# Query blocks built on chip instead of loaded, and second weights loaded in runs of eight rows

## The chip, the cores and the metric

The kernel runs on one core of a Trainium2 chip. The metric is the device time of one execution in microseconds (us). The kernel before took 828.49 us, the median of three runs (824.98, 828.49 and 830.10).

## The reference

Three parts follow each other. The first is a gated recurrence with 4 batches, 8 heads, 768 positions and head size 40:

```
C = f_stab * C + i_stab * outer(v_t, k_t)      # per head, 40 x 40
n = f_stab * n + i_stab * k_t
y_t = sigmoid(o_t) * (C @ q_t) / max(|n . q_t|, 1)
```

Its output is 3072 tokens of 320 numbers. A top-1 mixture of eight experts follows (`relu(x @ w1[e]) @ w2[e]`, with w1 320 x 1024 and w2 1024 x 320), and then a dense layer pair with 2048 hidden units (leaky ReLU, slope 0.01). In both products the hidden units are summed over, so their order is free as long as the columns of the first weights and the rows of the second are ordered alike.

## The kernel before, in words

**Recurrence.** It is computed in 24 steps: 6 chunks of 128 positions times 4 batches. A step has three groups g = 0, 1, 2 of 3, 3 and 2 heads. For a group TensorE makes the exponents of the decay (`exponents`, L1429 and L1431), the scores (`scores`, L1439), the products with the values of the group before (`values`, L1465), the product with the carried state (`from_state`, L1449) and the update of the state (`to_state`, L1457). ScalarE takes the exponential of the decay (L787) and copies the products out of PSUM (`inner`, L759). VectorE multiplies scores and decay (`weigh`, L1039, which `values` waits for), adds the part that comes from the state (`combine`, L1048), and advances the state (`advance`, L1060). At g = 0 it makes the denominator (L1069, L1072), at g = 2 it copies the logits of the step before last (`top`, L1077).

One matmul makes the scores of three heads. Its stationary operand is the keys of the group (120 rows: 3 heads times 40), and its moving operand is a block-diagonal query `qbd` of 120 rows by 3 blocks of 128 positions: block j holds the query of head j in rows 40j to 40j+39 and zeros elsewhere. In the kernel before, GpSimd clears the four `qbd` buffers once, and for each step SyncE's queue loads the three blocks by three DMAs (`load_q`, L339). The same query also arrives without the zeros in the first half of `qk`, by the DMA of `load_k` (L345), since `from_state` reads it. There are four input buffers, and the inputs of step st+2 are issued in `reload` of step st, in program order on SyncE's queue: query blocks, `qk`, keys by rows (L347), two decay vectors (L361, L363), values (L351), the output gate (L355), then for some steps the load or store of a weight unit, and last the store of an output tile (L410). TensorE starts a step when the one semaphore `in_landed` of its buffer has counted all eight of its input DMAs.

**Weights.** Each of ten units (eight experts and two halves of the dense layers) has five parts: k = 0, 1, 2 of the first weights and k = 3, 4 of the second. A unit is loaded in fp32 (`load_A`, L311 and L314; `load_B`, L320; in the expert stage by `load_unit` on ScalarE's queue), squared and summed by ScalarE (`square`, L728) to find a scale, then split in two fp16 halves: ScalarE writes the high half (`high`, L743) and VectorE the low half (`low`, L1032). This work is put between the work of the recurrence by tables that are written out by hand: `SQUARES`, `HIGHS` and `LOWS` give for a pair (step, place) the unit and the part. Places 0, 1 and 2 are the groups; 3 and 4 stand behind the last group. Units 2, 3, 0 and 1 are split in steps 5 to 22. Their twelve low parts with k below 3 stand at (5,2), (6,0), (6,2), (9,2), (10,2), (11,2), (14,2), (15,2), (16,2), (19,2), (20,2) and (21,2), their squares at place 1 in steps 6, 7, 8, 12, 13, 17, 18 and 23. After the steps of `SUMS_AT` (4, 8, 13 and 18) TensorE sums the squares of a unit, and waits for `top` before it.

The second weights are laid out in `slotB` as eight chunks of 128 rows: hidden unit 128n + p stands in partition p, chunk n. Chunk n of the first weights (columns 128n to 128n+127) makes the matching hidden units.

**Experts and dense layers.** After a routing stage come 31 pairs of a token tile and an expert (`h_product`, L1571; `y_product`, L1605), and then 24 tiles through the dense layers. The remaining six units are split beside them.

Of the kernel before, what the change touches and what calls it, by code (L numbers as in the profile page):

```python
# [64 lines left out]
def build(nc, qkT, k_in, v_in, o_in, ig, fg, wg_in, wA, wB, out):  # L65
    ctx = ExitStack()
    with ctx:
# [104 lines left out]
        o_landed = [sem(f"o_landed{i}") for i in range(NBUF)]  # L172
        in_landed = [sem(f"in_landed{i}") for i in range(NBUF)]
# [117 lines left out]

        def row_of(eng, x):

            if x >= NE:
                return x
            if x < NS:
                return (x - 2) % NE
            return eng.value_load(tab_ord[0:1, x:x + 1], min_val=0, max_val=NE - 3)
# [3 lines left out]
        def _(sp):  # L302
# [13 lines left out]
            def load_B(x):  # L316

                h = x % 2
                r = row_of(sp, x)
                sp.dma_start(stB[h].rearrange("p (n d) -> p n d", n=NF),  # L320
                             wB[ds(r, 1)].rearrange("a (n p) d -> p (a n) d", p=P)).then_inc(stgB_landed[h], 16)
# [11 lines left out]
            def load_q(c, b):  # L333

                i = buf(c, b)
                for j in range(GH):
                    n = sum(heads(g) > j for g in range(NG))
                    r = slice(j * D, (j + 1) * D)
                    sp.dma_start(qbd[i][r, j, 0:n, :],  # L339
                                 qkT[ds(c * B + b, 1), j, :, 0, 0:n, :].rearrange("a d g t -> (a d) g t")  # L340
                                 ).then_inc(in_landed[i], 16)

            def load_k(c, b):
                i = buf(c, b)
                sp.dma_start(qk[i][0:GH * D].rearrange("r n g t -> r (n g t)"),  # L345
                             qkT[ds(c * B + b, 1)].rearrange("a j d n g t -> (a j d) (n g t)")).then_inc(in_landed[i], 16)
                sp.dma_start(kn[i][:, :], k_in[ds(c * B + b, 1)].rearrange("a s d -> (a s) d")).then_inc(in_landed[i], 16)  # L347
# [18 lines left out]
            for b in range(2):  # L366
                load_k(0, b)
                sp.wait_ge(set_done, SETS[b])
                load_q(0, b)
                load_v(0, b)  # L370
# [3 lines left out]
            for b in range(2, B):  # L374
                load_k(0, b)
                sp.wait_ge(set_done, SETS[b])
                load_q(0, b)
                load_v(0, b)
                load_e(0, b)
                if b == 2:  # L380
                    load_A(2)
                load_o(0, b)
# [37 lines left out]
            def reload(c, b, st):  # L420
# [6 lines left out]
                if inputs:  # L427
                    sp.wait_ge(u_done, NG * (st - 1))
                    load_q(c2, b2)
# [49 lines left out]
        def _(pool):  # L479
# [8 lines left out]
            for i in range(2):  # L488
                g.memset(qbd[i][:, :, :, :], 0.0).then_inc(set_done, 1)
                g.memset(vv[i][:, :], 1.0).then_inc(set_done, 1)  # L490
                g.memset(emov[i][:, :].bitcast(F32), TWO_ONES).then_inc(set_done, 1)
# [21 lines left out]
            def late_set(i):  # L513

                g.memset(qbd[i][:, :, :, :], 0.0).then_inc(set_done, 1)
# [152 lines left out]
        def _(act):  # L668
# [18 lines left out]

            act.wait_ge(gate_chain, GATE_FIRST)
# [4 lines left out]
            act.copy(wgc[:, 0, :, :].rearrange("p k r -> p (k r)"), psT[:, 0:2 * BH]).then_inc(wgc_done, 1)  # L693
            act.wait_ge(set_done, SETS[1])
            act.wait_ge(gate_chain, GATE_SETS)
            act.wait_ge(parts_stored, 16)
            for b in range(2):
                act.dma_start(emov[b][0:3, :].rearrange("r (h t) -> r h t", h=H),
                              d_parts[0:3, b * H:(b + 1) * H, 0:P]).then_inc(in_landed[b], 16)
                act.dma_start(esta[b][3:6, :].rearrange("r (h t) -> r h t", h=H),  # L700
                              d_parts[3:6, b * H:(b + 1) * H, 0:P]).then_inc(in_landed[b], 16)

# [27 lines left out]
            def high(x, k):  # L730
# [5 lines left out]
                if k < 3:  # L736
                    o_ = slotA[SLOT[x]][:, k * FE:(k + 1) * FE]
# [41 lines left out]
            def step(c, b, st):  # L779
                for g in range(NG):  # L780
# [7 lines left out]
                    if u:  # L788
                        inner(u - 1)
                    job(st, g)  # L790
# [33 lines left out]
            def load_unit(x):  # L824
# [7 lines left out]
                for n in range(2):  # L832
                    act.dma_start(stA[h][n * KR:(n + 1) * KR, 2 * FE:3 * FE], m[2 * P:DM, :]).then_inc(stgA_landed[h], 16)
                act.dma_start(stB[h].rearrange("p (n d) -> p n d", n=NF),
                              wB[ds(r, 1)].rearrange("a (n p) d -> p (a n) d", p=P)).then_inc(stgB_landed[h], 16)
# [97 lines left out]
        def _(dve):  # L933
# [37 lines left out]
            assert n[0] == GATE_SETS, n[0]  # L971
            link(v.memset(gr0[:, P:S], 1.0))
# [42 lines left out]
            def low(y, k):  # L1015
# [4 lines left out]
                if k < 2:  # L1020
                    o_, h_ = slotA[t][:, (3 + k) * FE:(4 + k) * FE], slotA[t][:, k * FE:(k + 1) * FE]
                elif k == 2:
                    o_ = h_ = slotA[t][KR:P, 2 * FE:3 * FE]
                    x = x[KR:P, :]
# [60 lines left out]
            def step(c, b, st):  # L1085
                for g in range(NG):
# [10 lines left out]
                    advance(u, c, b, g)  # L1097
                    if g == 2 and st in SUMS_AT:
                        scale(SUMS_AT[st])
# [307 lines left out]
        def _(pe):  # L1407
# [98 lines left out]
            def step(c, b, st):  # L1506
                f = buf(c, b)
                pe.wait_ge(in_landed[f], landed(c, b))
                for g in range(NG):
                    u = st * NG + g  # L1510
                    i = (b * NG + g) % 2
                    exponents(u, g, f, i)
                    scores(u, g, f, i)
# [232 lines left out]
SETS = (3, 6, 11, 16)  # L1746
# [14 lines left out]
IN_PER_STEP = 16 * 8  # L1761
# [87 lines left out]

def landed(c, b):  # L1850
# [37 lines left out]
```

## Time and profile before

| | |
|---|---|
| median of three runs | 828.49 us |
| the profiled execution | 831.2 us |
| its span, first to last instruction | 829.4 us |
| mean granted TensorE clock | 0.972 |
| busy: TensorE, VectorE, ScalarE, GpSimd | 747.2, 501.5, 401.8, 171.1 us |
| bytes moved by DMA | 99.79 MB |

The profile is of one execution. Busy time is the time in which an engine executes an instruction. "PEld" is the loading of the stationary operand, which overlaps the matmuls (PE). A row of a timeline has the start, the duration, the engine, the line of the kernel, what is written and what is read, and in brackets how long the engine had been idle before and what ended it. An average hides the stages: the recurrence runs from 14.85 to 201.9 us, the experts to about 486 us, the dense layers to the end.

### The profile page before, as it was taken

To read this page: it belongs to the slowest core of one execution; us is meant where nothing else is said; L and a number is where in the kernel's file an instruction comes from. 1 tells how busy PE (TensorE), PEld (TensorE's weight loads), DVE (VectorE), ACT (ScalarE), POOL (GpSimd) and SP (SyncE) were. 2 spreads that over 40 slices of the span, in tenths; PEclk is the share of its full clock that TensorE was granted. 3 is DMA by queue.
4 is the path that set the end of the run, shared out by engine and by line. 5 is a ranking of instruction groups with operands and counts; after the bars stand their busy time and mean duration, and the time that the engine had idled before them with its cause. 6 is when DMAs were issued, how large, how long until landed. Compare 5 with 4: busy or idle time off the path is not lost.

```text
span 829.4 us, 17847 instructions
## 1 busy us (share of the span) xinstructions
PE 747.2 (90%) x6435; PEld 554.3 (67%) x6436; DVE 501.5 (60%) x1325; ACT 401.8 (48%) x785; POOL 171.1 (21%) x263
## 2 busy tenths in 40 slices
PE   2988989998269799999999989999999999999994
PEld 1777878887158688888888856555555555555552
DVE  7557767777766646765476766555455455554441
ACT  2656565757625456655654324343343443433432
POOL 6245655656041111111110000020010100100101
PEclk9999999999599999999999999999999999999998
DMA  6879998991062984497540000000000000000000
GB/s 163 236 188 284 304 313 283 289 281 41 0 203 92 361 305 177 143 348 284 155 153 3 2 2 1 1 33 1 1 32 2 32 0 0 32 0 1 32 1 32
DMA packets 44607, 99.79 MB, mean 120 GB/s; under 512 B 7823, under 2 KB 33423, under 8 KB 41967
## 3 DMA queue, kind: packets, MB, share of 16 engines
q1 hardware_dynamic: 35106, 67.65, 26.7%
q10 hardware_dynamic: 6780, 22.10, 7.8%
q0 software_dynamic: 2640, 9.01, 3.2%
q8 instruction: 46, 0.75, 0.4%
q14 instruction: 35, 0.28, 0.1%
HBM read 74.85 MB, written 23.89 MB: 119 GB/s over the span
## 4 chain that ended last, share of the span: by engine, by line
PE 82%; DVE 6%; issue 4%; DMA 3%; SPq 2%; ACT 1%; POOL 0%; DVEq 0%; ACTq 0%
PE bank L1571 33%; PE bank L1705 19%; PE bank L1605 11%; PE bank L1439 4%; PE bank L1465 4%; PE bank L1488 2%; PE bank L1449 2%; PE bank L1457 1%; PE bank L1561 1%; DMA vv<-v_in 1%; PE bank L1429 1%; PE bank L1431 1%; PE bank L1478 1%; PE bank L1682 1%; DMA slot<-v_in 1%
## 5 line engine op out<-in xcount | busy, mean ns | idle before, releaser
L1571 PE MATMUL bank<-stage,slot 128*128 128x512 f16 x768 | 181.1, 379 | 0.0
L1705 PE MATMUL bank<-slot,dec 128*128 128x320 f16 x768 | 159.1, 299 | 0.0
L1571 PE MATMUL bank<-qbd,slot 128*128 128x128 f16 x1984 | 119.1, 222 | 13.6 <-issue 10.1
L1571 PEld LDWEIGHTS bank<-qbd,slot 128*128 128x128 f16 x1984 | 115.1, 99 | 16.7 <-issue 16.3
L1571 PEld LDWEIGHTS bank<-stage,slot 128*128 128x128 f16 x768 | 75.1, 98 | 74.3 <-DVE stage L1371 0.2
L1375 DVE TENSOR_TENSOR qk<-stage,dec 128x512 f16<-128x512 f32 x96 | 66.5, 692 | 84.5 <-ACT dec L911 84.5
L1705 PE MATMUL bank<-slot,qk 128*128 128x320 f16 x384 | 114.8, 299 | 0.0
L911 ACT CAST dec<-stage 128x512 f16<-128x512 f32 x96 | 59.5, 620 | 102.4 <-PE bank L1705 71.2
L1371 DVE TENSOR_TENSOR stage<-bank,stage 128x512 f32<-128x512 f32 x96 | 66.3, 690 | 67.7 <-ACT stage L905 63.8
L1705 PEld LDWEIGHTS bank<-slot,dec 128*128 128x128 f16 x768 | 75.1, 98 | 44.3 <-DVE qk L1375 0.2
L905 ACT ACTIVATE stage<-bank 128x512 f32<-128x512 f32 x96 | 57.3, 597 | 95.7 <-PE bank L1571 94.7
L1605 PE MATMUL bank<-slot,emov 128*128 128x320 f16 x496 | 102.0, 299 | 1.8 <-issue 1.0
L660 POOL DMA_INDIRECT out<-stage,tok_i x24 | 23.7, 986 | 370.7 <-ACT stage L922 366.7
L852 ACT ACTIVATE emov<-bank 128x512 f16<-128x512 f32 x62 | 36.9, 597 | 90.7 <-PE bank L1571 87.9
L1605 PE MATMUL bank<-slot,esta 128*128 128x320 f16 x248 | 74.1, 299 | 0.4 <-issue 0.4
L1032 DVE SCALAR_TENSOR_TENSOR slot<-stage,wsc,slot 128x1024 f16<-128x1024 f32 (+2 forms) x50 | 69.4, 1398 | 0.4
L1274 DVE SCALAR_TENSOR_TENSOR esta<-bank,emov 128x512 f16<-128x512 f32 x62 | 42.4, 690 | 41.7 <-ACT emov L852 40.9
L1605 PEld LDWEIGHTS bank<-slot,emov 128*128 128x128 f16 x496 | 47.0, 98 | 19.6 <-issue 3.1
L743 ACT ACTIVATE slot<-stage,wsc 128x1024 f16<-128x1024 f32 (+1 forms) x50 | 59.8, 1228 | 0.0
L1039 DVE TENSOR_TENSOR dec<-bank,dec 128x384 f32<-128x384 f32 (+1 forms) x72 | 36.7, 510 | 27.4 <-ACT dec L787 20.1
L1705 PEld LDWEIGHTS bank<-slot,qk 128*128 128x128 f16 x384 | 37.6, 98 | 14.6
L1048 DVE SCALAR_TENSOR_TENSOR num<-bank,wgc,num 128x41 f32<-128x41 f32 x160 | 32.0, 252 | 20.5 <-ACT num L759 20.1
(264 smaller groups left out, 1145.8 us busy)
## 6 DMA issues: line engine op xcount, KB each, us to landing
slot<-d_w SPq DMA_DIRECT2D x12, 1280.0 KB, 6.9
d_w<-slot ACTq DMA_DIRECT2D x4, 2560.0 KB, 10.2
stage<-wB SPq DMA_DIRECT2D x6, 1280.0 KB, 12.2
stage<-wA SPq DMA_DIRECT2D x6, 1024.0 KB
d_w<-slot SPq DMA_DIRECT2D x4, 1280.0 KB, 9.9
stage<-wB ACTq DMA_DIRECT2D x4, 1280.0 KB, 15.0
qk<-qkT SPq DMA_DIRECT2D x12, 360.0 KB
slot<-qkT SPq DMA_DIRECT2D x12, 360.0 KB
```

The costliest lines, as they stand in the source:

```text
L743: a.activation(o_, t, ACT.Copy, scale=sc).then_inc(hi_done, 1)
L852: a.activation(hh[i][:, q * 512:(q + 1) * 512], bank[2 * i + q][:, :], ACT.Relu).then_inc(m_hh, 1)
L905: a.activation(ft[f % 2], bank[f % 2][:, :], ACT.Copy, scale=0.01).then_inc(f_t, 1)
L911: a.copy(fhi[f % 2], fgl[f % 2]).then_inc(f_hi, 1)
L1032: v.scalar_tensor_tensor(o_, x, sc, h_, ALU.mult, ALU.subtract).then_inc(lo_done, 1)
L1039: v.tensor_tensor(dec[i][:, 0:w], psS[i][:, 0:w], dec[i][:, 0:w], ALU.mult).then_inc(p_done, 1)
L1274: v.scalar_tensor_tensor(hl[i][:, q * 512:(q + 1) * 512], bank[2 * i + q][:, :], 0.0, hh[i][:, q * 512:(q + 1) * 512], ALU.max, ALU.subtra ...
L1371: v.tensor_tensor(fgl[f % 2], bank[f % 2][:, :], ft[f % 2], ALU.max).then_inc(f_g, 1)
L1375: v.tensor_tensor(flo[f % 2], fgl[f % 2], fhi[f % 2], ALU.subtract).then_inc(f_lo, 1)
L1571: ins = t_.matmul(pf, a[:, col:col + P], x(k), start=(q == 0), stop=(q == len(ops) - 1))
L1605: ins = t_.matmul(bank[4 + i][:, 0:DM], x[i][:, f * P:(f + 1) * P], slotB[s][:, c0:c0 + DM], start=(f == 0 and q == 0), stop=(f == NF - 1 ...
L1705: ins = t_.matmul(bank[4 + q][:, 0:DM], x[f % 2][:, q * P:(q + 1) * P], slotB[2 + f // NF][:, c0:c0 + DM], start=(f == 0 and z == 0), stop ...
```

## The change

Three things change.

1. `load_q` and the clearing of `qbd` go. The whole block-diagonal operand is made on chip from the query in `qk`: ScalarE makes blocks 0 and 1, VectorE block 2, each as the query times a column of `bdm`, a table of ones and zeros that says which rows belong to which head. This is done one step ahead, at group 2 in steps 1 to 3 and at group 1 from step 4 on. `qk` gets a semaphore of its own, `qk_landed`, for which both engines wait, and TensorE waits for both builders before the first scores of a step.
2. The second weights are loaded so that a partition holds eight rows that follow each other in memory (hidden units 8p to 8p+7), one run of 10,240 bytes instead of eight of 1,280.
3. To match, `high` and `low` read the columns of the first weights at a stride of eight fp32 numbers (32 bytes) for k below 3; what they write is contiguous as before.

```diff
-            def load_q(c, b):
-                i = buf(c, b)
-                for j in range(GH):
-                    n = sum(heads(g) > j for g in range(NG))
-                    r = slice(j * D, (j + 1) * D)
-                    sp.dma_start(qbd[i][r, j, 0:n, :],
-                                 qkT[ds(c * B + b, 1), j, :, 0, 0:n, :].rearrange("a d g t -> (a d) g t")
-                                 ).then_inc(in_landed[i], 16)
...
-                             wB[ds(r, 1)].rearrange("a (n p) d -> p (a n) d", p=P)).then_inc(stgB_landed[h], 16)
+                             wB[ds(r, 1)].rearrange("a (p n) d -> p (a n) d", p=P)).then_inc(stgB_landed[h], 16)
...
+        def by_chunk(t):
+            return t.rearrange("p (n q) -> p n q", n=NF)
+        def by_unit(t):
+            return t.rearrange("p (q n) -> p n q", n=NF)
...
+            def query(st):                                   # ScalarE
+                i = st % NBUF
+                if st < 2:
+                    act.wait_ge(const_done, CONSTS)
+                if st >= NBUF:
+                    act.wait_ge(s_done, NG * (st - NBUF + 1))
+                act.wait_ge(qk_landed[i], 16 * (st // NBUF + 1))
+                for j in range(GH - 1):
+                    ins = a.activation(qbd[i][0:GH * D, j, :, :], qs[i][0:GH * D, :, :], ACT.Copy,
+                                       scale=bdm[0:GH * D, j * D1:j * D1 + 1])
+                ins.then_inc(qa_built, 1)
...
                 if k < 3:
-                    o_ = slotA[SLOT[x]][:, k * FE:(k + 1) * FE]
+                    o_ = by_chunk(slotA[SLOT[x]][:, k * FE:(k + 1) * FE])
+                    t = by_unit(t)
...
                     if u:
                         inner(u - 1)
+                    if g == query_at(st) and 1 <= st < NST - 1:
+                        query(st + 1)
                     job(st, g)
...
+            def query(st):                                   # VectorE, the same waits
+                j = GH - 1
+                v.tensor_scalar(qbd[i][0:GH * D, j, 0:NG - 1, :], qs[i][0:GH * D, 0:NG - 1, :],
+                                bdm[0:GH * D, j * D1:j * D1 + 1], None, ALU.mult).then_inc(qv_built, 1)
+            query(0)
+            query(1)
...
                     advance(u, c, b, g)
+                    if g == query_at(st) and 1 <= st < NST - 1:
+                        query(st + 1)
...
                     exponents(u, g, f, i)
+                    if g == 0:
+                        pe.wait_ge(qa_built, st + 1)
+                        pe.wait_ge(qv_built, st + 1)
                     scores(u, g, f, i)
...
+def query_at(st):
+    return 2 if st < 4 else 1
```

On VectorE `query(0)` and `query(1)` stand behind the clearing of `esta` and ahead of the scans of the gates; on ScalarE they stand on either side of the issue of the first decay loads.

## Rows read from the trace of the kernel before

**Rows 1.** Windows by stage: length, busy per engine (instructions), granted clock, DMA share, GB/s.

```profile
14.85:201.90 187.05, 170.72 (x1393) 149.01 (x1393) 130.56 (x440) 115.78 (x289) 100.32 (x169) 0.97 0.86 251
...
232.70:486.00 253.30, 232.81 (x2947) 200.84 (x2947) 165.61 (x409) 132.19 (x234) 31.33 (x32) 0.99 0.52 181
```

**Rows 2.** Timeline of TensorE: the four steps (5, 6, 12, 13) that began late.

```profile
54.52 0.23 PE L1429 MATMUL bank<-emov,esta 128*128 128x128 bf16 x1 [1.30 <-DMA vv<-v_in]
64.32 0.23 PE L1429 MATMUL bank<-slot 128*128 128x128 bf16 x1 [2.74 <-DMA slot<-v_in]
...
109.45 0.23 PE L1429 MATMUL bank<-emov,esta 128*128 128x128 bf16 x1 [0.83 <-DMA vv<-v_in]
119.03 0.23 PE L1429 MATMUL bank<-emov,esta 128*128 128x128 bf16 x1 [2.55 <-DMA vv<-v_in]
```

**Rows 3.** Windows of steps 6, 13 and 16, from one turn (L1478) to the next.

```profile
65.37:73.88 8.51, 8.51 (x61) 7.55 (x60) 5.95 (x19) 5.14 (x14) 5.50 (x18) 0.80 0.92 295
...
120.08:130.89 10.81, 9.04 (x62) 7.71 (x61) 5.57 (x26) 6.47 (x14) 4.42 (x9) 0.84 0.92 305
...
144.63:151.49 6.86, 6.86 (x60) 6.12 (x60) 5.17 (x19) 4.02 (x11) 3.54 (x7) 1.00 1.07 333
```

**Rows 4.** Chain of waits, 105 to 125 us: start, duration, what.

```profile
109.90 9.09 DMA vv<-v_in
```

**Rows 5.** Timeline of SyncE's queue: the three issues of one step's query blocks.

```profile
111.24 1.14 SPq L339 DMA_DIRECT2D slot<-qkT  x3
```

**Rows 6.** DMA queues, 371 to 374 us, a second-weight load alone: packets, MB, share.

```profile
q10 hardware_dynamic: 619, 0.77, 76.3%
```

**Rows 7.** DMA queues, 273 to 283 us, the read of `d_w` in 10,240-byte rows.

```profile
q1 hardware_dynamic: 142, 1.29, 30.9%
```

**Rows 8.** Groups of VectorE by shape: `low`, a strided reduction, a contiguous one.

```profile
L1032 DVE SCALAR_TENSOR_TENSOR slot<-stage,wsc,slot 128x1024 f16<-128x1024 f32 x20 | 26.0, 1310 | 0.0
...
L1168 DVE TENSOR_REDUCE own<-qbd 128x24 f32<-128x192 f32 x1 | 0.6, 626 | 0.0
...
L1144 DVE TENSOR_REDUCE qbd<-qbd 128x24 f32<-128x192 f32 x1 | 0.4, 353 | 0.0
```

**Rows 9.** Groups of ScalarE by shape: a six-element strided copy, a contiguous copy.

```profile
L674 ACT COPY wlr<-zero 128x72 f32<-128x72 f32 x1 | 0.2, 245 | 0.0
...
L709 ACT COPY gnl<-xreg 32x6 f32<-32x6 f32 x1 | 0.2, 199 | 0.0
```

**Rows 10.** Timeline of VectorE in step 16: `low`, `weigh` of group 0, `combine` of group 1, next `low`.

```profile
144.43 1.37 DVE L1032 SCALAR_TENSOR_TENSOR slot<-stage,wsc,slot 128x1024 f16<-128x1024 f32 x1
145.73 0.54 DVE L1039 TENSOR_TENSOR dec<-bank,dec 128x384 f32<-128x384 f32 x1
...
150.49 0.59 DVE L1048 SCALAR_TENSOR_TENSOR num<-bank,wgc,num 128x41 f32<-128x41 f32 x3 [1.08 <-ACT num L759]
151.40 1.28 DVE L1032 SCALAR_TENSOR_TENSOR slot<-stage,wsc,slot 64x1024 f16<-64x1024 f32 x1
```

**Rows 11.** Timeline of TensorE and ScalarE in step 16: `values` of group 0, `inner` of group 1.

```profile
146.88 0.81 PE L1465 MATMUL bank<-vv,dec 128*128 128x96 f32 x6
...
150.20 0.26 ACT L759 COPY num<-bank 128x123 f32<-128x123 f32 x1 [1.41 <-PE bank L1465]
```

**Rows 12.** Groups of ScalarE: copies with a scale from SBUF, and a square.

```profile
L867 ACT ACTIVATE qk<-num,sxs 128x320 f32<-128x320 f32 x16 | 8.9, 553 | 15.5 <-DVE sxs L1264 15.5
...
L868 ACT ACTIVATE qk<-num,sxs 128x64 f32<-128x64 f32 x16 | 5.3, 334 | 0.0
```

**Rows 13.** Groups of VectorE: multiplications by a scalar, SBUF to SBUF, fp32.

```profile
L1353 DVE TENSOR_SCALAR qk<-xreg,sxt 128x320 f32<-128x320 f32 x8 | 3.1, 387 | 0.3
...
L1354 DVE TENSOR_SCALAR qk<-xreg,sxt 128x64 f32<-128x64 f32 x8 | 2.0, 250 | 0.0
```

**Rows 14.** Timeline at the start: the first `values` of TensorE.

```profile
19.90 0.91 PE L1465 MATMUL bank<-vv,dec 128*128 128x96 f32 x6 [1.14 <-DVE dec L1039]
```

**Rows 15.** Groups of ScalarE: the square of a part.

```profile
L728 ACT ACTIVATE slot<-stage 128x1024 bf16<-128x1024 f32 x15 | 15.9, 1063 | 0.0
```

More of the change, by code:

```diff
@@ L172, in build @@
         o_landed = [sem(f"o_landed{i}") for i in range(NBUF)]
+        qk_landed = [sem(f"qk_landed{i}") for i in range(NBUF)]
+        qa_built, qv_built = sem("qa_built"), sem("qv_built")
         in_landed = [sem(f"in_landed{i}") for i in range(NBUF)]
@@ L345, in load_k @@
                 sp.dma_start(qk[i][0:GH * D].rearrange("r n g t -> r (n g t)"),
-                             qkT[ds(c * B + b, 1)].rearrange("a j d n g t -> (a j d) (n g t)")).then_inc(in_landed[i], 16)
+                             qkT[ds(c * B + b, 1)].rearrange("a j d n g t -> (a j d) (n g t)")).then_inc(qk_landed[i], 16)
                 sp.dma_start(kn[i][:, :], k_in[ds(c * B + b, 1)].rearrange("a s d -> (a s) d")).then_inc(in_landed[i], 16)
@@ L368, in _ @@
                 sp.wait_ge(set_done, SETS[b])
-                load_q(0, b)
                 load_v(0, b)
@@ L376, in _ @@
                 sp.wait_ge(set_done, SETS[b])
-                load_q(0, b)
                 load_v(0, b)
@@ L428, in reload @@
                     sp.wait_ge(u_done, NG * (st - 1))
-                    load_q(c2, b2)
                     load_k(c2, b2)
@@ L488, in _ @@
             for i in range(2):
-                g.memset(qbd[i][:, :, :, :], 0.0).then_inc(set_done, 1)
                 g.memset(vv[i][:, :], 1.0).then_inc(set_done, 1)
@@ L513, in late_set @@
             def late_set(i):
-                g.memset(qbd[i][:, :, :, :], 0.0).then_inc(set_done, 1)
                 g.memset(vv[i][:, H * D1:VW], 1.0).then_inc(set_done, 1)
@@ L834, in load_unit @@
                 act.dma_start(stB[h].rearrange("p (n d) -> p n d", n=NF),
-                              wB[ds(r, 1)].rearrange("a (n p) d -> p (a n) d", p=P)).then_inc(stgB_landed[h], 16)
+                              wB[ds(r, 1)].rearrange("a (p n) d -> p (a n) d", p=P)).then_inc(stgB_landed[h], 16)
             def store_unit(x):
@@ L971, in _ @@
             assert n[0] == GATE_SETS, n[0]
+            def query(st):
+                i = st % NBUF
+                if st < 2:
+                    dve.wait_ge(const_done, CONSTS)
+                if st >= NBUF:
+                    dve.wait_ge(s_done, NG * (st - NBUF + 1))
+                dve.wait_ge(qk_landed[i], 16 * (st // NBUF + 1))
+                j = GH - 1
+                v.tensor_scalar(qbd[i][0:GH * D, j, 0:NG - 1, :], qs[i][0:GH * D, 0:NG - 1, :],
+                                bdm[0:GH * D, j * D1:j * D1 + 1], None, ALU.mult).then_inc(qv_built, 1)
+            query(0)
+            query(1)
             link(v.memset(gr0[:, P:S], 1.0))
@@ L1020, in low @@
                 if k < 2:
-                    o_, h_ = slotA[t][:, (3 + k) * FE:(4 + k) * FE], slotA[t][:, k * FE:(k + 1) * FE]
+                    o_, h_ = (by_chunk(slotA[t][:, n_ * FE:(n_ + 1) * FE]) for n_ in (3 + k, k))
+                    x = by_unit(x)
                 elif k == 2:
-                    o_ = h_ = slotA[t][KR:P, 2 * FE:3 * FE]
-                    x = x[KR:P, :]
+                    o_ = h_ = by_chunk(slotA[t][KR:P, 2 * FE:3 * FE])
+                    x = by_unit(x[KR:P, :])
                 else:
@@ L1745 @@
 LATE = 1 + 5 + 5
-SETS = (3, 6, 11, 16)
+SETS = (2, 4, 8, 12)
 TWO_ONES = 1.0019378662109375
@@ L1760 @@
 TURN = 2
-IN_PER_STEP = 16 * 8
+IN_PER_STEP = 16 * 4
 HALF_ROW, BIG_ROW = -(P / 2 - 0.25), P * 1.5 * 2.0 ** 23
```

## The prediction

> **What bounds the kernel now.** I read the windows by stage first. The recurrence takes 187.05 us, and TensorE is busy in 170.72 of them; VectorE is busy 130.56 (70%), ScalarE 115.78, and the DMA engines 86% of the time [rows 1]. A change that takes bytes from the DMA engines and puts work on ScalarE and VectorE trades a nearly full resource for two that have room on average, so I looked next at what TensorE's 16 us of idleness wait for. The timeline of TensorE has four steps that began late because an input had not landed: 1.30, 2.74, 0.83 and 2.55 us, 7.4 us together [rows 2]. Behind two of them the granted clock of the step is down, 0.80 over 8.51 us and 0.84 over 10.81 us [rows 3]: the engine had been idle, came back at 1.2 GHz for a while, and lost about 0.20 x 8.51 + 0.16 x 10.81 = 3.4 us. So late inputs cost some 10.9 us. An undisturbed step takes 6.86 us with TensorE never idle, and VectorE busy 5.17 and ScalarE 4.02 [rows 3]. The other stages matter less: in the expert stage TensorE is busy 232.81 of 253.30 us and VectorE 65% [rows 1].
>
> **Part 1, transfers removed.** The chain of waits shows that the values of step 13 were issued at 109.90 and landed 9.09 us later [rows 4]: a queue of bytes ahead of them. The change takes from this queue a query load per step and makes the second-weight load cheaper. A second-weight load moved 0.77 MB in 76.3% of 3.0 us, so its 1.31 MB cost 3.9 us of all 16 engines [rows 6]; 1.29 MB in 10,240-byte rows cost 30.9% of 10 us, 3.1 us [rows 7]. So the longer runs save 0.8 us per load. A packet of 1,280 bytes costs 2.29 us x 16 / 619 = 59 ns, and a query load is 120 rows, so 0.44 us of 16 engines, or up to twice that if its rows do not spread evenly. In the 30 us ahead of step 13 lie three or four query loads and one second-weight load: 2 to 3.5 us. SyncE's queue also gets 1.14 us per step back [rows 5]. That covers the 0.83 and 2.55 us. Steps 5 and 6 hang on a chain of SyncE's queue (the late gates are stored, then twelve small loads are issued) that the change shortens by two query issues and some queueing. I take the 1.30 us as gone, the 2.74 as 1.2, and half of step 6's clock loss as kept (0.8). Gain: 10.9 - 2.0 = 8.9 us. Bounds: 3 us if only half the queueing goes, 11 if all waits go.
>
> The Trainium skill, "DMA: Bandwidth & Descriptors", Specifications, gives 512 bytes as the least transfer for line rate; by it 1,280-byte rows are at line rate already and the longer runs would save nothing, 0.8 us less before step 13. The two measured prices do not agree with that (3.9 against 3.1 us), and I go by them.
>
> **Part 2, the query on ScalarE and VectorE.** A copy with a per-partition scale takes 553 ns at 320 elements and 334 at 64, 0.855 ns per element [rows 12], so 608 at 384 and about 1.1 us for two that overlap a little. VectorE's block takes 250 + 192 x 0.535 = 353 ns [rows 13]. Where they lie:
> - The start: VectorE makes two blocks ahead of its scans, 0.7 us, and TensorE's first `values` already wait for VectorE (1.14 us) [rows 14]. On the path: +0.7.
> - Group 1 on VectorE: `combine` of group 1 is preceded by 1.08 us of idleness [rows 10], so 0.35 us there is hidden.
> - Group 1 on ScalarE: before `inner` of group 1 it is idle 1.41 us [rows 11], so 1.1 us is hidden, unless a square stands at the same place. A square takes 1.06 us and a read of its sum behind it [rows 15]. Then `inner` comes about 0.5 us late and takes `combine` and the end of VectorE's step with it. That is so in steps 6, 7, 8, 12, 13, 17 and 18, seven times; I charge six, since step 6 is absorbed by its late start. +3.0 (bounds 0 and 5).
> - GpSimd's clearings go; TensorE's first wait is for the decay loads and not for them: 0.
> - The new waits. `query(st+1)` stands some 4.5 us ahead of the step that needs it, and behind it on ScalarE are the exponential of group 2 and `inner`, on VectorE `weigh` of group 2. `values` of group 2 need these about 1.3 us into the next step, so `qk` must have landed about 0.6 us before that step begins. The rest of the inputs lands 1.5 us or so behind `qk` and is needed when the step begins, which is as strict. 0 in the sum; the first rival prices it.
>
> **Part 3, strided reads.** The trace has no weight split at a stride. The nearest row on VectorE: a reduction of 192 numbers read at a stride of 96 bytes takes 626 ns, and the same contiguous 353 [rows 8]: 1.42 ns more per element. A contiguous `low` of 1,024 takes 1.31 us [rows 8]; with that price it takes 2.77. Ends: +0 (32 bytes may be free) and +1.46. I take +1.4, since both strides leave the neighbour unread each time.
>
> What it costs is read from step 16 [rows 10, 11]. `low` began at 144.43, `weigh` of group 0 could begin at 145.73 and ended at 146.27, and `values` began at 146.88. So there are 0.6 us of room, and 1.4 more on `low` makes `values` 0.8 late. Does it come back later in the step? `values` of group 0 to the copy of group 1's products took TensorE from 146.88 to 150.20; then `inner`, `combine` and the rest up to the next `low` took until 151.40; then 2.7 of `low` and 0.54 of `weigh`: 151.4 + 2.7 + 0.55 = 154.7, or 7.8 us from `values` to `values` where TensorE needs 6.86. So 0.95 us per step in which a `low` with k below 3 stands at place 2. There are eleven, and the one at (5,2) hides under what is left of step 6's late start: 10 x 0.95 = 9.5, and 0.5 for the one at (6,0). +10.0 (bounds 0 and 12).
>
> ScalarE's `high` reads at the same stride. The only strided row there is six elements: 199 ns, where 245 - 66 x 0.855 = 189 would be contiguous [rows 9, 12], 1.7 ns per element if it means anything. With 1.4 us more on a `high`, group 1's decay comes 0.6 us late against steps as they are, but TensorE is by then late itself; I charge 0.1 per step, +1.1 (0 to 4).
>
> The Trainium skill, "Advanced Engine Details and Errata", SBUF Cachelines, says that SBUF has lines of 16 bytes, that a read needs two hits in a line for full speed, and that every access to another line is penalised; it gives no number. Its rule would put ScalarE beside VectorE; with the full 1.4 us there the sum would be some 3 us higher. VectorE's two reductions agree with it.
>
> In the expert stage VectorE gets 18 longer parts and ScalarE 15. VectorE is idle 35% of it [rows 1]; only where two such parts fall in one pair (the last ones) do I see it late: +0.7 (0 to 4).
>
> **Sum.** -8.9 + 0.7 + 3.0 + 10.0 + 1.1 + 0.7 = +6.6 us. The profiled execution took 831.2 us (span 829.4), 2.7 above the median, so 837.8 in its own time and 835 against the median of 828.5.
>
> **Rivals.**
> - **The wait comes back on ScalarE (slower).** At steps 6, 12 and 13 the queue of bytes is long, and `query` asks for `qk` 4.5 us ahead of the step. Where a square follows it (step 12, whose query is step 13's), `qk` must be there 2.1 us ahead of the step and not 0.6, as the square's 1.3 us also stand before the exponential. If `qk` lands later than that, ScalarE and VectorE stand still, TensorE starves, and its clock falls as before. It decides from about 1.5 us less relief than I reckoned. For it: landing took 9 us [rows 4]. Against: `qk` is now first in its step. Price: 7 of the 8.9 us don't come, so +13.6, 842.
> - **The stride is free (faster).** A stride of 32 bytes is a third of the one measured. Then 10.0, 1.1 and 0.7 go: -8.9 + 0.7 + 3.0 = -5.2 us, 823. With fuller relief 821.
> - **The stride costs, but the relief is larger and queries hide:** -11 + 0.7 + 10 = 0, 828.
>
> **How the numbers follow.** Forecast 0.52, first rival 0.20, second 0.20, third 0.08. A change of 1% is 8.3 us, about what can be told from no change. The forecast's own range is 827 to 842; two fifths of it lie over 836.8. Slower by over 1%: 0.52 x 0.37 + 0.20 x 0.9 = 0.37. Faster by over 1%: 0.4 of the second rival and a little of the rest, 0.11. Within 1%: 0.52. The range 821 to 844 takes in the middle of every case.
>
> **What would show it.** The forms of L1032's successor with k below 3 at 2.5 to 2.8 us (the stride) or at 1.3 (second rival), and the like for `high`; in steps 14 to 16 a turn-to-turn time of 7.6 to 7.9 us and TensorE idle before `values` of group 0 with VectorE's `weigh` named; steps 12 and 13 without a DMA wait; the second-weight load in about 128 packets. ScalarE idle before the copies of `query` with a DMA named would be the first rival. I am wrong if strided parts cost nothing, or if VectorE's longer parts fit in room that I have not seen.

## The result, and the profile after

The changed kernel takes 838.03 us, the median of four runs (835.97 to 841.79), against 829.3 us for the kernel before in the same comparison (four runs). The ratio is 1.012, with a 95% interval of 1.0067 to 1.0173: slower by about 1.2%. The forecast was 835 us with a range of 821 to 844. The profiled execution took 841.79 us with a span of 840.0, so it lies 3.8 us above its own median; that of before lay 2.7 above the 828.49 us of its own three runs. The spans differ by 10.6 us, and that is what the stages below divide.

The windows of the changed kernel, with the columns of [rows 1]: the recurrence, the same stretch for its first line and then steps 6, 13 and 16 from one turn (now L1509) to the next, and step 19.

```profile
14.85:201.90 187.05, 170.27 (x1324) 143.61 (x1323) 140.11 (x441) 139.76 (x317) 98.17 (x159) 0.95 0.77 230
...
67.95:76.63 8.68, 7.62 (x60) 6.11 (x60) 8.58 (x21) 8.61 (x18) 5.97 (x17) 1.00 0.94 256
122.22:131.66 9.44, 7.99 (x62) 6.54 (x62) 7.09 (x28) 7.93 (x18) 5.22 (x8) 0.92 0.64 179
146.71:153.99 7.28, 7.28 (x60) 6.11 (x60) 6.21 (x20) 5.82 (x13) 3.58 (x7) 1.00 1.02 349
...
171.03:180.79 9.76, 8.69 (x60) 7.57 (x60) 6.20 (x20) 5.65 (x12) 3.88 (x7) 0.83 0.50 157
```

ScalarE's busy time in that stretch rises from 115.78 to 139.76 us, VectorE's from 130.56 to 140.11, and the DMA share falls from 0.86 to 0.77. Step 16, the undisturbed one, takes 7.28 us where it took 6.86 [rows 3]. What the instructions cost is in the groups by shape:

```profile
L1061 DVE SCALAR_TENSOR_TENSOR slot<-stage,wsc,slot 128x1024 f16<-128x1024 f32 x20 | 41.8, 2096 | 0.6 <-ACT slot L754 0.6
L1061 DVE SCALAR_TENSOR_TENSOR slot<-stage,wsc,slot 128x1280 f16<-128x1280 f32 x20 | 30.7, 1545 | 0.0
...
L995 DVE TENSOR_SCALAR qbd<-qk,bdm 120x256 f32<-120x256 f32 x12 | 5.8, 493 | 0.0
```

```profile
L754 ACT ACTIVATE slot<-stage,wsc 128x1024 f16<-128x1024 f32 x30 | 63.8, 2153 | 0.0
L754 ACT ACTIVATE slot<-stage,wsc 128x1280 f16<-128x1280 f32 x20 | 26.8, 1356 | 0.0
L692 ACT ACTIVATE slot<-slot,bdm 120x384 f32<-120x384 f32 x24 | 13.6, 624 | 0.0
```

The same `high` in the kernel before:

```profile
L743 ACT ACTIVATE slot<-stage,wsc 128x1024 f16<-128x1024 f32 x30 | 33.5, 1143 | 0.0
```

`low` (L1061) of 1,024 columns takes 2,096 ns for 1,310 [rows 8], and `high` (L754) takes 2,153 for 1,143. The forms of 1,280 columns are still read contiguously. The query copies take 618 or 624 ns each on ScalarE, and VectorE's block 444 or 493.

What TensorE waits for from 14 to 215 us (total, times, longest):

```profile
PE bank L1496 <- DVE dec L1068: 8.0, 8, 3.5
PE bank L1509 <- issue: 4.9, 6, 1.5
PE bank L1535 <- issue: 2.9, 2, 1.5
PE bank L1519 <- ACT xw L761: 1.9, 1, 1.9
PE bank L1470 <- ACT qbd L692: 0.8, 1, 0.8
PE bank L1470 <- ACT slot L692: 0.8, 1, 0.8
```

Of the kernel before, for the same wait:

```profile
PE bank L1465 <- DVE dec L1039: 3.9, 4, 2.0
```

From 14 us on no wait for a transfer is left. The waits for VectorE's weighing (L1068) have grown from 3.9 to 8.0 us, and there are two new ones of 0.8 us for ScalarE's query blocks, at the starts of steps 3 and 4. The first wait of all, for the first decay loads, lies ahead of this window and is still there, but it ends 2 us earlier. First before, then after:

```profile
14.88 0.27 PE L1429 MATMUL bank<-emov,esta 128*128 128x128 bf16 x1 [8.24 <-DMA esta<-d_parts]
...
12.84 0.27 PE L1460 MATMUL bank<-emov,esta 128*128 128x128 bf16 x1 [6.07 <-DMA esta<-d_parts]
```

I cut each profile at two turns, which stand in TensorE's timeline: that of the iteration of step 4 (46.60 in before, 52.78 after) and that of iteration 24, the one behind the last step (201.88 and 210.23).

| profile | up to turn 4 | turn 4 to 24 | behind it | span |
|---|---|---|---|---|
| before | 46.6 | 155.3 | 627.5 | 829.4 |
| after | 52.8 | 157.4 | 629.8 | 840.0 |

So 6.2 us come before turn 4, 2.2 in the recurrence behind it, and 2.3 after it. The 2.2 are a difference of two large terms, as the experiments show.

### The profile page after: what moved, and what is told of

The parts are those of the page before. It is cut to its first block, busy times and chain, and to the rows that moved or that the text cites. A ratio compares the mean times of both kernels' runs of the same rounds, so it can differ in the third digit from the quotient of the medians.

```text
span 840.0 us, 17911 instructions
## 1 busy us (share of the span) xinstructions
PE 760.7 (91%) x6435; PEld 559.9 (67%) x6436; DVE 531.1 (63%) x1349; ACT 452.1 (54%) x833; POOL 174.8 (21%) x259
## 4 chain that ended last, share of the span: by engine, by line
PE 83%; DVE 8%; issue 5%; ACT 2%; DMA 1%; POOL 0%; ACTq 0%; SPq 0%; DVEq 0%; POOLq 0%
PE bank L1605 33%; PE bank L1739 18%; PE bank L1639 12%; PE bank L1496 5%; PE bank L1470 4%; PE bank L1519 2%; PE bank L1488 2%; PE bank L1480 1%; PE bank L1595 1%; PE bank L1509 1%; PE bank L1460 1%; PE bank L1462 1%; PE bank L1716 1%; DVE slot L1061 1%; DVE dec L1068 1%
## 5 line engine op out<-in xcount | busy, mean ns | idle before, releaser
L1605 PE MATMUL bank<-stage,slot 128*128 128x512 f16 x768 | 181.1, 379 | 0.0
L1605 PE MATMUL bank<-qbd,slot 128*128 128x128 f16 x1984 | 121.6, 224 | 11.7 <-issue 11.6
L1605 PEld LDWEIGHTS bank<-qbd,slot 128*128 128x128 f16 x1984 | 117.2, 101 | 15.5 <-issue 15.0
L1061 DVE SCALAR_TENSOR_TENSOR slot<-stage,wsc,slot 128x1024 f16<-128x1024 f32 (+2 forms) x50 | 93.3, 1875 | 0.9 <-ACT slot L754 0.6
L754 ACT ACTIVATE slot<-stage,wsc 128x1024 f16<-128x1024 f32 (+1 forms) x50 | 90.1, 1834 | 0.0
L1068 DVE TENSOR_TENSOR dec<-bank,dec 128x384 f32<-128x384 f32 (+1 forms) x72 | 36.6, 508 | 33.6 <-ACT dec L798 30.0
L770 ACT COPY num<-bank 128x123 f32<-128x123 f32 (+1 forms) x72 | 18.1, 251 | 43.1 <-PE bank L1496 42.7
```

Source lines behind the costliest of these rows:

```text
L754: a.activation(o_, t, ACT.Copy, scale=sc).then_inc(hi_done, 1)
L1061: v.scalar_tensor_tensor(o_, x, sc, h_, ALU.mult, ALU.subtract).then_inc(lo_done, 1)
L1068: v.tensor_tensor(dec[i][:, 0:w], psS[i][:, 0:w], dec[i][:, 0:w], ALU.mult).then_inc(p_done, 1)
L1605: ins = t_.matmul(pf, a[:, col:col + P], x(k), start=(q == 0), stop=(q == len(ops) - 1))
```

## The experiments

All were timed beside the kernel before: 12 runs of each (10 where only the place of the query changes, 6 with runs of four rows), and 29 to 35 of before, with medians of 828.85 to 829.73 us. My theory at this point: reads at a stride, the start and the place of the query cost what the relief of the DMA engines cannot pay back. The rivals: all of the loss is from building queries, or all of it is from the strided reads.

**Queries on chip alone.** Both `wB` loads and the three reads go back to the forms of before:

```diff
-            return t.rearrange("p (n q) -> p n q", n=NF)
+            return t
...
-                             wB[ds(r, 1)].rearrange("a (p n) d -> p (a n) d", p=P)).then_inc(stgB_landed[h], 16)
+                             wB[ds(r, 1)].rearrange("a (n p) d -> p (a n) d", p=P)).then_inc(stgB_landed[h], 16)
```

> The changed kernel with the query blocks built on chip, but the second weights loaded as in the kernel before and the first weights read contiguously. My theory, from the two traces: the queries built on chip cost the start (turn of step 4 is 6.2 us later than before) and give back some 5 us of waits for transfers in the recurrence, and what they do not touch is the clash on ScalarE in step 19 and the tail; so 830 us (826 to 833), against 829 before and 838 after, and the strided high and low instructions are back at 1.14 and 1.31 us. Rival (all of the loss is from building the queries): 838 or more. Second rival (all of the loss is from the reads at a stride, and the queries are pure relief): 824 or less.

Measured: 828.51 us, ratio 0.9999 (0.997 to 1.0028). From turn 4 to 24 this kernel takes 148.7 us, 6.5 less than before, with no wait for a transfer; up to turn 4 it takes 52.9, 6.3 more. The two cancel. Building the queries is not what makes the change slow.

**Long runs and strided reads alone.** The kernel before with the diff's other half.

> The kernel before with the second weights loaded in runs of eight rows and the columns of the first weights read at a stride, queries still loaded by DMA. My theory: twelve steps of the recurrence lengthen by some 0.4 us each (the VectorE read takes 2.10 us for 1.31, the ScalarE read 2.15 for 1.14), the stretch behind the recurrence by 2.2 us, and the cheaper load gives back about 1 us: 835 us (831 to 838) against 829 before; the first step's wait and its clock are as before. Rival (all of the loss is from building the queries): 829 or less, as this kernel does not build them. Second rival (all is from the strided reads): 838 or more.

Measured: 831.28 us, ratio 1.0029 (0.9998 to 1.006). The two halves alone come to 0% and +0.3%, and together to +1.2%: they are not additive. My own number, 835, was too high. The rivals' numbers, 829 or less and 838 or more, were missed as well, the first by 2 us. This made the question what the strided reads meet in each kernel.

**Runs of two rows, and of four.** A run of b rows makes the stride b elements of 4 bytes. The chunks of the first weights then stand in another order, which TensorE's loads follow:

```diff
-            return t.rearrange("p (n q) -> p n q", n=NF)
+            return t.rearrange("p (b m) -> p b m", b=2)
...
-            return t.rearrange("p (q n) -> p n q", n=NF)
+            return t.rearrange("p (m b) -> p b m", b=2)
...
-                             wB[ds(r, 1)].rearrange("a (p n) d -> p (a n) d", p=P)).then_inc(stgB_landed[h], 16)
+                             wB[ds(r, 1)].rearrange("a (n p b) d -> p (a n) (b d)", p=P, b=2)).then_inc(stgB_landed[h], 16)
...
-                w = f * P + off
+                w = (f % 2 * (NF // 2) + f // 2) * P + off
```

> The changed kernel, but the second weights in runs of two rows (2,560 bytes) and the columns of the first weights read at a stride of 8 bytes for 32. My theory is that a strided read pays by how far apart its elements lie, in some small unit of the memory: at 8 bytes two elements share what one takes at 32, so VectorE's 1,024 columns take between 1.31 and 1.7 us for 2.10 and ScalarE's between 1.14 and 1.65 for 2.15, and the time is 832 us (829 to 835). Rival (every read that is not contiguous pays the same): the instructions stay at 2.10 and 2.15 us and the time is 838. If rows of 2,560 bytes load slower than rows of 10,240, the load of the second weights takes longer than the 12.0 us of the changed kernel, up to the 15.0 us of rows of 1,280 bytes.

> As the kernel with runs of two rows, with runs of four (5,120 bytes) and a stride of 16 bytes. If the price goes by 16 byte lines, each element has a line of its own here as at 32 bytes: 2.10 and 2.15 us, and the time of the changed kernel, 838 (835 to 840). If the price grows evenly with the distance: some 1.5 to 1.8 us and 834 to 836. If any stride costs the same, 838 too, and then the kernel with runs of two is at 838 as well, which tells the first theory from this one.

Measured: 829.05 us (ratio 1.0004, 0.9973 to 1.0034) with runs of two, 838.05 (1.0111, 1.006 to 1.0163) with runs of four. The groups by shape, of runs of two:

```profile
L754 ACT ACTIVATE slot<-stage,wsc 128x1024 f16<-128x1024 f32 x30 | 35.9, 1222 | 0.0
...
L1061 DVE SCALAR_TENSOR_TENSOR slot<-stage,wsc,slot 128x1024 f16<-128x1024 f32 x20 | 26.0, 1307 | 0.0
```

and of runs of four:

```profile
L754 ACT ACTIVATE slot<-stage,wsc 128x1024 f16<-128x1024 f32 x30 | 63.6, 2148 | 0.0
...
L1061 DVE SCALAR_TENSOR_TENSOR slot<-stage,wsc,slot 128x1024 f16<-128x1024 f32 x20 | 41.7, 2097 | 0.4 <-ACT slot L754 0.4
```

A stride of 8 bytes costs VectorE nothing and ScalarE 0.08 us; 16 bytes cost as much as 32. The price is a step between 8 and 16 bytes, not a slope. That is what the rule in the Trainium skill, "Advanced Engine Details and Errata", SBUF Cachelines, leads to (lines of 16 bytes, two hits in one for full speed), and here it has numbers. These two kernels are alike but for the stride and the length of the runs, so their difference is the price of the strided reads beside on-chip queries, less what runs of four rows give over runs of two: 9.0 us by the medians. From turn 4 to 24 it is 155.15 against 147.39 us, 7.8.

**The other two corners with loaded queries.** To see what the same reads cost there, I took the long runs without the stride, and the stride without the long runs. In both the hidden units of the two weight matrices no longer match.

> The kernel before with the second weights loaded in runs of eight rows and everything read contiguously; what leaves is the matching of hidden units between the two weight matrices, so it computes other products of the same size. It removes the four waits for transfers (7.4 us in the profile of before) without a strided read. My theory: a strided pair costs 0.3 to 0.5 us per step and about 8 us in all, queries on chip or not, so this kernel is about 8 us below the one with the strided reads (831.3): 823.5 us (821 to 826). Rival (with loaded queries the strided reads cost only the 2.7 us that lie between runs of eight and runs of two; the other 6 are a cost of doing both on ScalarE): 829 (827 to 830).

> The kernel before with the second weights loaded in its own rows of 1,280 bytes, and the columns of the first weights read at a stride of 32 bytes; what leaves is again the matching of hidden units. My theory: the full price of the strided reads, less what the waits for transfers in steps 5, 6, 12 and 13 hide (a step that is late itself waits less): 836 us (833 to 838), and those waits sum to 4 to 7 us for 7.4. Rival (the price is small without queries on ScalarE): 831.5 (830 to 832.5).

Measured: 827.01 us (ratio 0.9961, 0.9934 to 0.9988) and 833.21 (1.0037, 1.0012 to 1.0061). With queries loaded, the strided reads thus cost 4.3 us beside long runs (831.28 - 827.01) and 3.8 beside short ones (833.21 - 829.39), and 9.0 with queries built on chip. The interval of each ratio is 2 to 3 us to either side, so the 4.3 and the 3.8 are rough. Both my 836 and my 823.5 were too far out, since I took the full price in both; 827.01 lies at the edge of the rival's range, by which the missing part is a cost of doing strided reads and queries on the same ScalarE. Where it went is in the waits of TensorE from 40 to 215 us. First long runs without the stride:

```profile
PE bank L1429 <- DMA slot<-v_in: 2.6, 3, 1.3
...
PE bank L1429 <- DMA vv<-v_in: 1.6, 1, 1.6
PE bank L1465 <- DVE dec L1039: 0.6, 1, 0.6
```

then the stride without long runs:

```profile
PE bank L1475 <- DVE dec L1049: 2.3, 5, 1.0
PE bank L1439 <- DMA slot<-v_in: 0.8, 1, 0.8
```

then both:

```profile
PE bank L1475 <- DVE dec L1049: 2.7, 6, 1.0
```

4.2 us of waits for transfers become 0 once VectorE is late (0.8 without long runs, for 7.4 in the kernel before, [rows 2]): a step that is made late by a read finds its inputs landed. Nearly all of the 4.2 us stands at the starts of three steps, 7, 13 and 18:

```profile
72.45 0.23 PE L1429 MATMUL bank<-slot 128*128 128x128 bf16 x1 [1.03 <-DMA slot<-v_in]
...
116.68 0.23 PE L1429 MATMUL bank<-emov,esta 128*128 128x128 bf16 x1 [1.60 <-DMA vv<-v_in]
...
154.82 0.23 PE L1429 MATMUL bank<-slot 128*128 128x128 bf16 x1 [1.34 <-DMA slot<-v_in]
```

The turns of four kernels show what that does. A step is counted here from its turn to the next one, so the start of step 7 falls into step 6:

| us | queries loaded, long runs, no stride | the same, 32 bytes | price | queries on chip, 8 bytes | the same, 16 bytes | price |
|---|---|---|---|---|---|---|
| step 6 | 8.07 | 8.56 | +0.5 | 7.11 | 8.71 | +1.6 |
| step 12 | 8.63 | 7.52 | -1.1 | 7.13 | 7.59 | +0.5 |
| step 17 | 8.38 | 7.50 | -0.9 | 7.12 | 7.60 | +0.5 |
| step 16 | 6.86 | 7.28 | +0.4 | 6.86 | 7.27 | +0.4 |
| turn 4 to 24 | 149.36 | 152.22 | +2.9 | 147.39 | 155.15 | +7.8 |

Steps 6, 12 and 17, which hold the three waits, make 4.0 of the 4.9 us between the two prices. In a step without a wait, such as 16, a strided pair costs 0.4 us whether ScalarE builds queries or not, so a fuller ScalarE is not the reason there; step 19, where the two do meet on ScalarE, makes 0.7 us of the difference. The strided reads take the place of a wait that was there. With queries on chip no such wait is left to hide behind, and the full price is paid. Each column is one profile; the two with loaded queries reach turn 4 at nearly the same time (50.03 and 49.60 us), so the start does not explain their difference. Between before (46.60) and the stride without long runs (49.60) it may explain a part.

**Runs of two rows with loaded queries.** It is the diff of runs of two rows, put on the kernel before.

> The kernel before with its queries loaded by DMA, and the second weights in runs of two rows with columns read at 8 bytes. The kernel before with runs of eight took 831.3 us, with strided reads of 2.13 and 2.16 us; here they are 1.36 and 1.23. My theory: some 12 steps lose their 0.4 us and the stretch behind the recurrence its 2 us, while the load of the second weights still takes less time than in rows of 1,280 bytes: 825 us (822 to 828). Rival (the relief of the DMA needs the long rows of 10,240 bytes): the waits for transfers at 55 to 65 and 110 to 130 us come back, 829.

Measured: 828.55 us, ratio 1.0003 (0.9972 to 1.0033). The rival's number. My 825 was missed. Waits for transfers remain (3.2 and 0.9 us). The runs of eight rows without a stride have 827.01; that is 1.5 us less, but the intervals overlap, so it is not shown that eight rows are worth more than two here.

**The place of the query.**

```diff
-    return 2 if st < 4 else 1
+    return 0 if st in (19, 22) else 1
```

> The changed kernel with both reads at a stride kept, and only the place of the query building changed: after the exponential of group 1 in steps 1 to 3 as well (it was after that of group 2), and after that of group 0 in steps 19 and 22, where the changed kernel puts it right ahead of a strided high read on ScalarE. My theory: steps 3 and 4 no longer wait for ScalarE's block (0.8 us each, 1.6 in all), and step 19 loses the idle and slow stretch of 2.9 us and step 22 part of its 1.1: 834 us (832 to 836) against 838. Rival (ScalarE is simply too full with 3.3 us more of work, wherever it stands): no change, 838 (837 to 839).

Measured: 835.83 us, ratio 1.0095 (1.0065 to 1.0124); 838.03 without the edit. About 2 us, inside the uncertainty of the pair. In its profile the two waits for L692 are gone. Step 19 still takes 1.9 us longer than in before (2.9 in the changed kernel), and of that the granted clock has the larger share. Step 19 in this kernel, and in the one with runs of four rows, which has the query where the changed kernel has it:

```profile
165.29:174.06 8.77, 8.69 (x59) 7.55 (x60) 6.20 (x20) 5.67 (x12) 3.84 (x7) 0.81 0.45 142
...
170.18:178.29 8.11, 7.05 (x59) 6.12 (x60) 5.62 (x20) 5.64 (x12) 3.95 (x7) 1.00 0.40 124
```

Without the edit TensorE is idle for 1.1 us of the step (8.11 less 7.05; 9.76 less 8.69 in the changed kernel), with it for 0.1. That 1.1 us is the clash on ScalarE. The other 1.7 us of the changed kernel go with a granted clock of 0.83, which the edit did not change (0.81) and which was 1.00 with runs of four.

**The start.** VectorE's two blocks move to GpSimd:

```diff
+            pool.wait_ge(const_done, CONSTS)
+            for i in range(2):
+                pool.wait_ge(qk_landed[i], 16)
+                g.tensor_scalar(qbd[i][0:GH * D, GH - 1, 0:NG - 1, :], qs[i][0:GH * D, 0:NG - 1, :],
+                                bdm[0:GH * D, (GH - 1) * D1:(GH - 1) * D1 + 1], None, ALU.mult).then_inc(qv_built, 1)
             pool.wait_ge(gate_chain, GATE_SETS)
...
-            query(0)
-            query(1)
             link(v.memset(gr0[:, P:S], 1.0))
```

> The kernel with runs of two rows (829 us here), with VectorE's query blocks of steps 0 and 1 built by GpSimd, so that nothing stands ahead of VectorE's scans; the later ones stay on VectorE. My theory: the 1.38 us of the two blocks push the first weighing from 19.3 to 20.4 us, and TensorE, which begins 2 us earlier than before, idles 3.5 us there for 1.1; without them the weighing is back at 19.0, the idle at 2.1, and the turn of step 4 some 1.4 to 3 us earlier: 826.5 us (825 to 828). Rival (the start is late because TensorE begins early and then falls to its lower clock, whatever VectorE does): 829 as without the edit, with a granted clock of 0.50 to 0.65 from 30 to 37 us.

> Runs of two rows, GpSimd's blocks at the start, and the places as in the kernel that only changes places. My theory: 1.4 to 3 us from the start, 1.6 from steps 3 and 4, and 0 to 0.5 from steps 19 and 22, where the high read is 1.23 us here and not 2.15: 824.5 us (823 to 827). Rival (places are worth something only beside the slow strided read): as runs of two rows with GpSimd's blocks, 826.5; if neither edit is worth anything, 829.

> Runs of two rows with GpSimd's blocks at the start (825.0 us), and the query building after the exponential of group 1 in steps 1 to 3, as everywhere else; steps 19 and 22 stay as they were. My theory: the waits of 0.8 us at the starts of steps 3 and 4 go: 823.5 us (822 to 825.5). Rival (the start is in any case within what the clock of the first 40 us does from run to run): 825 to 826.5.

Measured: 825.01 (ratio 0.9965, 0.9935 to 0.9995), 826.37 (0.9968, 0.9937 to 1.0) and 825.94 us (0.996, 0.9938 to 0.9983). The start edit is worth 2.7 to 4.0 us against 829.05, with an uncertainty of about as much. The edits of place add nothing that can be told on top: my 824.5 and 823.5 were missed, and both kernels came out at their rivals' numbers. With runs of two rows, GpSimd's blocks and the query at place 1 everywhere, the kernel is about 0.4% faster than the kernel before and 1.4% faster than the changed one (825.94 against 838.03 us).

**The stride on TensorE.** Everything of the last kernel, with runs of eight rows and contiguous reads on ScalarE and VectorE. The first weights' columns are picked by the weight load:

```diff
-                w = f * P + off
+                w = f
...
-                    ins = t_.matmul(pf, a[:, col:col + P], x(k), start=(q == 0), stop=(q == len(ops) - 1))
+                    ins = t_.matmul(pf, a[:, col:col + FE - NF + 1:NF], x(k), start=(q == 0), stop=(q == len(ops) - 1))
```

> The same kernel as the last, but the second weights in runs of eight rows, all reads of ScalarE and VectorE contiguous, and the stride of the hidden units taken where TensorE loads the first weights: 128 columns of half floats 16 bytes apart for 128 side by side, 2,752 loads of 98 or 99 ns. My theory, from the weight loads lying beside the matmuls (75.1 us of loads by 181.1 of matmuls in the second stage, 114.0 by 118.3 in the stage with the pairs): loads that do not grow leave the time at the last kernel's, 823.5 us, less up to 2 for the longer rows. Rival (TensorE's load pays for the distance as VectorE and ScalarE do, some 1.6 to 1.9 times): 1,984 loads of 160 to 190 ns lie beside matmuls of 60 ns per 128 columns and set the pace, 60 to 180 us more, 880 to 1,000 us. Middle case (a few ns per load, only in the stage with the pairs): 825 to 835.

Measured: 834.04 us, ratio 1.0074 (1.0047 to 1.0101). That is inside the range of the middle case, but the loads grew by 46 to 48 ns each and not by a few: 1.5 times, near the rival's 1.6, whose time was far too long. The groups of weight loads and matmuls by shape, of this kernel:

```profile
L1608 PEld LDWEIGHTS bank<-qbd,slot 128*128 128x128 f16 x1984 | 129.6, 148 | 13.2 <-issue 12.9
L1608 PEld LDWEIGHTS bank<-stage,slot 128*128 128x128 f16 x768 | 109.1, 144 | 44.6 <-DVE stage L1405 0.2
...
L1608 PE MATMUL bank<-qbd,slot 128*128 128x128 f16 x1984 | 132.4, 229 | 10.1 <-issue 10.0
```

and of its partner, the last kernel, which has runs of two rows and loads 128 columns side by side:

```profile
L1608 PEld LDWEIGHTS bank<-qbd,slot 128*128 128x128 f16 x1984 | 115.4, 100 | 16.0 <-issue 15.4
L1608 PEld LDWEIGHTS bank<-stage,slot 128*128 128x128 f16 x768 | 75.1, 98 | 74.3 <-DVE stage L1405 0.2
...
L1608 PE MATMUL bank<-qbd,slot 128*128 128x128 f16 x1984 | 119.7, 222 | 12.3 <-issue 12.2
```

A load at 16 bytes takes 144 to 148 ns for 98 to 100. With 512 moving columns it hides (181.1 us of matmuls in both); with 128 it does not, and 12.7 us of matmul time come back as 8.1 us of the median. In the profiles 7.2 of them lie behind turn 24 (636.0 against 628.8 us).

## Why the prediction was right

The sign and the main mechanism held. That 835 lies within 3 us of 838.03 is in part luck, since several terms were mis-sized and offset each other: the strided reads were put 3 us too high, the start 2 us or more too low. Point by point:

**Waits for transfers: right.** All four of [rows 2] are gone. From turn 4 to 24, runs of two with on-chip queries take 7.9 us less than before. Each query that shares a place with a square costs the step 0.26 to 0.5 us there (step 17 takes 7.12 us for 6.86), some 2 us in all, so the relief alone was about 9.9 us; the step said 8.9. It went by the second-weight load being cheaper in long rows; the loads from ScalarE's queue do land in 12.0 us for 15.0, but the experiments show that taking the query loads away is enough by itself, and that the long runs by themselves leave 4.2 us of waits.

**Query on ScalarE and VectorE: cost right, place half right.** Two copies take 1.12 us for my 1.1; VectorE's block 0.44 to 0.49 for 0.35. The term of 3.0 for squares came to about 2. What failed is the "0" for the new waits: in steps 2 and 3 the query stands behind group 2, and steps 3 and 4 start 0.8 us late each, 1.6 us in all.

**The start: the step that was mis-sized most.** I wrote +0.7, and the profile has +6.2 up to turn 4, of which the two waits of 0.8 us are a part. The row that answers to [rows 14]:

```profile
20.96 1.60 PE L1496 MATMUL bank<-vv,dec 128*128 128x96 f32 x6 [3.50 <-DVE dec L1068]
```

VectorE's two blocks took 1.38 us ahead of the scans, the first weighing came at 20.35 for 19.29, and TensorE, which now begins at 12.84 for 14.88 (a gain that I had not foreseen), idled 3.50 us for 1.14. But this stretch also varies from one profile to the next, and so does the granted clock in it. Here is 30 to 38 us of the changed kernel:

```profile
30.00:38.00 8.00, 7.98 (x45) 6.70 (x45) 5.25 (x13) 3.18 (x8) 2.97 (x4) 0.57 0.36 97
```

and of the kernel that differs in the query's place:

```profile
30.00:38.00 8.00, 8.00 (x71) 6.82 (x72) 6.44 (x17) 5.76 (x16) 3.99 (x6) 1.00 0.46 111
```

The five kernels with loaded queries give TensorE the same instructions up to there (they differ in the rows of the first second-weight load), and reach turn 4 at 44.6, 46.6, 49.6, 49.6 and 50.0 us. So some of the 6.2 is the luck of the profile. Like against like it is about 3 us: 52.8 against 49.6 to 50.0 with the low clock in both, and 47.7 (the kernel that differs in place, without the two waits of 0.8) against 44.6 with the full clock in both. My term was low by 2 us at least, and by 5.5 if all of the profile's 6.2 were real. The start edit gave back 2.7 to 4.0 us by the medians.

**Strided reads: mechanism right, prices wrong in both directions.** I took +1.4 us for VectorE's `low`, from a reduction; it is +0.79 (2,096 against 1,310 ns). I gave ScalarE's `high` 0.1 us per step because its only strided row had six elements; it is +1.0 us per instruction, the larger of the two. Step 16 follows the path that I wrote. VectorE and TensorE there:

```profile
146.51 2.10 DVE L1061 SCALAR_TENSOR_TENSOR slot<-stage,wsc,slot 128x1024 f16<-128x1024 f32 x1
...
148.53 0.54 DVE L1068 TENSOR_TENSOR dec<-bank,dec 128x384 f32<-128x384 f32 x1
149.12 0.74 PEld L1496 LDWEIGHTS bank<-vv,dec 128*128 128x128 f32 x6 [0.62 <-DVE dec L1068]
```

`low` ends at 148.6, the weighing at 149.07, and `values` wait 0.62 us. My loop (from `low` through `values`, `inner` and `combine` to the next `low`) with 2.07 us for `low` gives 7.1 us a step, where 7.28 was measured. Runs of four against runs of two show eight such steps at 0.40 to 0.48 us, more in steps 6 (+1.6), 19 (+0.9) and 22 (+0.75), and 1.1 us in four others: 7.8 us, where I had said 11.1. How the 0.4 divides between the two engines was not tried with one engine alone.

**Expert stage.** Behind turn 24 the profiles of all kernels but the last one lie between 623.7 and 630.3 us without a pattern in the strides, so the +0.7 can be neither shown nor refuted; the medians leave about 1.2 us (9.0 less 7.8).

The sum of the profile: +6.2 (up to turn 4), -6.5 (on-chip queries from there to turn 24), +8.7 (strided reads and long runs there, 157.45 against 148.74), +2.3 (behind it), or +10.6 us within rounding. The rivals: no DMA wait came back ahead of ScalarE's copies, and the stride was not free.

## What to carry to other kernels

A strided read of fp32 numbers was nearly free at 8 bytes and had its full price at 16: choose the layout of a transfer so that the reads behind it stay at 8 bytes or less, even if the rows become shorter. The relief of a wait and a new delay are not additive while the wait still stands: an edit that looks cheap beside an existing wait shows its full price once another edit has removed it, so time the halves of a change both apart and together. Keep work off the engine that the first dependent instruction waits for: with two blocks of 1.38 us ahead of VectorE's scans the first weighing came 1.06 us later, while TensorE was ready 2 us earlier. Whether such work costs more than its duration is not shown, since the same stretch varies by more than that from profile to profile.

## What the runs showed of the hardware

- Strided fp32 reads of 1,024 columns: VectorE 1,307 ns at 8 bytes, 2,097 at 16 and 2,096 at 32; ScalarE 1,143 contiguous (1,142 with on-chip queries), 1,222 at 8 bytes, 2,148 at 16, 2,153 at 32. From 16 bytes on the two engines pay 0.77 and 0.98 ns more per element.
- A half-float weight load of TensorE of 128 columns takes 98 to 100 ns side by side and 144 to 148 with the columns 16 bytes apart.
- The same instructions of TensorE up to turn 4 ended up to 5.4 us apart in five profiles (44.63 to 50.03 us). In all five TensorE is idle for 2.00 us first, for the same weighing; that wait ends at 27.01 us in the earliest and at 29.31 in the latest, so 2.3 us were lost before it. Behind it the granted clock differs: from 28 to 40 us it is 1.00 in the earliest and 0.72 in the latest, with 0.50 from 32 to 36 us (2.4 and 1.2 GHz), which is some 3.4 us of full clock.
